# Attention of batch 1 by ranges of queries, with the scaling pass ahead of the mask and the turns a step later

**Trace summary.** How to read it: one execution, slowest core, us unless ns; L and a number is a source line. 1 busy time by engine, 2 the same in 40 slices (tenths; PEclk the granted TensorE clock), 3 DMA queues, 4 the chain that set the end, 5 groups by cost and what they waited for, 6 DMA issues and landing times.

```text
span 1253.8 us, 20215 instructions
## 1 busy us (share of the span) xinstructions
PE 1122.9 (90%) x7472; PEld 1065.0 (85%) x7472; DVE 577.1 (46%) x1233; ACT 565.6 (45%) x1042; POOL 580.4 (46%) x846
## 2 busy tenths in 40 slices
PE   4756566998989989979899799989999999999998
PEld 3645566998989979979899799989989898999997
DVE  4666655677767767767776111362111111111111
ACT  4554545665656656656565233463222222222221
POOL 5665656866646656656654222242323232323221
PEclk9676878999999999989999899999999999999999
DMA  3223223322122131121210401251010101010000
GB/s 97 78 74 96 87 83 102 104 60 90 56 78 64 56 104 50 55 90 62 83 42 20 145 1 51 93 187 33 1 51 1 51 1 51 1 51 1 26 1 25
DMA packets 51633, 75.23 MB, mean 60 GB/s; under 512 B 7760, under 2 KB 28752, under 8 KB 51536
## 3 DMA queue, kind: packets, MB, share of 16 engines
q1 hardware_dynamic: 51536, 73.95, 18.9%
HBM read 55.05 MB, written 18.87 MB: 59 GB/s over the span
## 4 chain that ended last, share of the span: by engine, by line
PE 74%; POOL 7%; DVE 5%; DMA 5%; issue 5%; ACT 4%; SPq 1%; DVEq 0%; ACTq 0%; POOLq 0%
PE h_ps L522 17%; PE s_ps L522 14%; PE y_ps L537 12%; PE t_ps L559 11%; PE o_ps L494 7%; PE o_ps L559 5%; PE t_ps L480 5%; PE s_ps L471 3%; DMA xc<-xs_lo 3%; DVE pt_lo L808 2%; DVE probs L795 2%; POOL wout_lo L381 1%; DVE probs L787 1%; POOL x_pair L376 1%; POOL win_lo L381 1%
## 5 line engine op out<-in xcount | busy, mean ns | idle before, releaser
L522 PE MATMUL h_ps<-xc,win_hi 128*128 128x256 f32 (+1 forms) x1152 | 242.8, 305 | 27.0 <-DMA xc<-xs_lo 27.0
L795 DVE SCALAR_TENSOR_TENSOR probs<-probs,thresh,expo 128x576 f32<-128x576 f32 x144 | 171.1, 1188 | 134.7 <-POOL thresh L364 97.3
L390 POOL TENSOR_TENSOR g_lo<-g,g_hi 128x384 fp32r<-128x384 f32 x96 | 97.2, 1012 | 284.0 <-ACT g_hi L681 284.0
L522 PEld LDWEIGHTS h_ps<-xc,win_hi 128*128 128x128 f32 x1152 | 188.5, 194 | 31.3 <-issue 28.3
L387 POOL TENSOR_TENSOR g_lo<-g,g_hi 128x256 fp32r<-128x256 f32 x144 | 106.7, 741 | 211.5 <-ACT g_hi L679 211.1
L522 PE MATMUL s_ps<-xc,win_hi 128*128 128x384 f32 (+1 forms) x768 | 179.2, 320 | 8.0 <-DMA xc<-xs_lo 8.0
L522 PE MATMUL h_ps<-xc,win_lo 128*128 128x256 f32 (+1 forms) x576 | 171.3, 297 | 0.0
L537 PE MATMUL y_ps<-g_hi,wout_hi 128*128 128x256 f32 x576 | 161.9, 281 | 3.7 <-POOL g_lo L387 3.7
L537 PE MATMUL y_ps<-g_hi,wout_lo 128*128 128x256 f32 x576 | 161.6, 281 | 0.0
L537 PE MATMUL y_ps<-g_lo,wout_hi 128*128 128x256 f32 x576 | 161.2, 280 | 0.0
L631 ACT ACTIVATE expo<-probs,neg_max 128x576 f32<-128x576 f32 x144 | 111.9, 777 | 98.2 <-DVE probs L787 97.9
(11 more groups left out here) (75 smaller groups left out, 2329.4 us busy)
## 6 DMA issues: line engine op xcount, KB each, us to landing
k_raw<-kT_dram SPq DMA_DIRECT2D x64, 144.0 KB, 2.8
v_raw<-v_dram SPq DMA_DIRECT2D x32, 160.0 KB, 2.5
q_raw<-qT_dram SPq DMA_DIRECT2D x32, 144.0 KB, 2.8
xs_hi<-x_hi SPq DMA_DIRECT2D x16, 288.0 KB, 2.1
xs_lo<-x_pair SPq DMA_DIRECT2D x16, 288.0 KB, 2.1
xc<-xs_hi SPq DMA_DIRECT2D x9, 512.0 KB, 4.4
xc<-xs_lo SPq DMA_DIRECT2D x9, 512.0 KB, 5.3
y<-stage_y SPq DMA_DIRECT2D x18, 256.0 KB, 2.2
```

The lines of the kernel that those rows point to most:

```text
L522: last = pe.matmul(h[:, 0:width], w[:, f, kb, :], x[:, part, kb, :], start=(kb == 0 and k == 0), stop=(kb == KB - 1 and k == 2))
L795: dve.scalar_tensor_tensor(p, p, thresh[:, u % 2:u % 2 + 1], expo[:], ALU.is_le, ALU.mult, accum_out=sums[:, u % 2:u % 2 + 1]).then_inc(ma ...
```

**Timings so far.**

- median of 3 runs: 1253.52 us
- the profiled execution's own time: 1255.57 us
- its span: 1253.8 us
- PE busy: 1122.9 us (90%)
- DVE busy: 577.1 us (46%)
- ACT busy: 565.6 us (45%)
- POOL busy: 580.4 us (46%)
- granted TensorE clock, mean: 0.948

**Reference program.**

```python
# q, k, v: 4 batches x 8 heads x 576 x 64; x: 2304 tokens x 512; both layers 512 -> 2048 -> 512
scores = scale * np.matmul(q, k.transpose(0, 1, 3, 2))
thresh = np.max(scores, axis=-1, keepdims=True) - tau
scores = np.where(scores >= thresh, scores, -1000000000.0)
attn = np.exp(scores - np.max(scores, axis=-1, keepdims=True))
attn = attn / (np.sum(attn, axis=-1, keepdims=True) + 1e-09)
x = np.matmul(attn, v)          # then laid out as tokens x 512
h = x @ w_in                    # first layer
x = (h * np.clip(h + 3.0, 0.0, 6.0) / 6.0) @ w_out
h = x @ w2_in                   # second layer
return (h - np.tanh(h)) @ w2_out
```

**Modification.** Pair by pair becomes a list of visits. The four pairs of batch 0 are visited twice, first for their first 256 queries ("low", 4 units), then for the other 320 ("high", 5 units); the other 12 pairs are visited once ("all", 9 units). It remains 144 units, and there are 20 visits. k and v of batch 0 are loaded and split in both of its visits. x leaves in 32 events (256 or 320 tokens of a pair), not 16. A hidden block stands in step SLOT[m]: the first in step 24, 32 blocks over 55 steps, and then 32 over 36. The last step is 147, and 93 blocks lie in the steps (96 before). probs has four buffers (three before), k_raw two (one before). Chunks of x are loaded and waited for by 128 features at a time. The split of the first layer's weights follows W1_ORDER.

On DVE the order of a step was mask(n), take_low(n-2), gate, take_scores(n+1), invert(n); it becomes gate, take_scores(n+1), invert(n-1), mask(n), take_low(n-2). Turns and P times V come one step later, and the contraction ends the step. Normalising stays on GpSimd, for unit n-1 in step n.

```diff
+SHAPES = {"low": (0, 1, 5, 6), "high": (2, 3, 4, 7, 8), "all": tuple(range(9))}
+VISITS = ([(p, "low") for p in range(4)] + [(p, "high") for p in range(4)]
+          + [(p, "all") for p in range(4, 16)])
...
+CHUNK = 16
+SLOT = ([24 + i * 55 // 32 for i in range(32)] + [79 + i * 36 // 32 for i in range(32)]
+        + [116 + i * 36 // 32 for i in range(32)])
+LAST_STEP = N + 3
+LOAD_X_AT = [21] + [SLOT[CHUNK * c - 1] + 1 for c in range(1, 6)]
+SLOT_AT = {n: m for m, n in enumerate(SLOT) if n <= LAST_STEP}
+LATE = len(SLOT_AT)
...
-            probs = sb("probs", [P, 3, PADDED])
+            probs = sb("probs", [P, 4, PADDED])
...
 # GpSimd
             for n in range(LAST_STEP + 1):
+                if n - 1 in Q_AT:
+                    pool.wait_ge(eps_added, min(n, N))
+                    q_lo(Q_AT[n - 1])
+                if n - 1 in K_AT:
+                    k_lo(K_AT[n - 1])
+                if n - 1 in V_AT:
+                    v_lo(V_AT[n - 1])
+                if n - 1 in W1_AT:
+                    split_w1(W1_AT[n - 1])
+                k = ENDING.get(n - 5)
+                if k in EVENT_OF:
+                    x_lo(EVENT_OF[k])
+                if n + 1 < N:
+                    threshold(n + 1)
+                if 0 <= n - 1 < N:
+                    normalize(n - 1)
+                if n in SLOT_AT:
+                    split_g(SLOT_AT[n])
                 if n < N:
                     add_eps(n)
...
 # TensorE
-            for n in range(LAST_STEP):
-                m = hidden_of(n)
+            for n in range(LAST_STEP + 1):
+                m = SLOT_AT.get(n)
                 if m is not None:
                     hidden(m)
                 if n + 1 < N:
                     score(n + 1)
-                m = contract_of(n)
-                if m is not None:
-                    contract(m)
-                k = ending_at(n - 2)
-                if k is not None:
-                    times_v(k)
-                if 0 <= n - 1 < N:
-                    turn(n - 1)
-
-            hidden(LATE)
-            hidden(LATE + 1)
-            for m in range(LATE, M1 + M2):
+                if 0 <= n - 2 < N:
+                    turn(n - 2)
+                if n - 3 in ENDING:
+                    times_v(ENDING[n - 3])
+                if m is not None and m >= 2:
+                    contract(m - 2)
+
+            for m in range(LATE - 2, M1 + M2):
...
 # ScalarE
             for n in range(LAST_STEP + 1):
...
+                m = SLOT_AT.get(n)
+                if n in TAKE_Y_AT:
+                    take_y(TAKE_Y_AT[n])
+                if m is not None:
+                    activate(m)
                 if 0 <= n - 2 < N:
                     take_turned(n - 2)
...
                 if m is not None:
                     round_g(m)
+                if n - 4 in ENDING:
+                    halve_o(ENDING[n - 4])
+                k = ENDING.get(n - 5)
+                if k in EVENT_OF:
+                    round_x(EVENT_OF[k])
+                if n in K_AT:
+                    k_hi(K_AT[n])
+                if n in Q_AT:
+                    q_hi(Q_AT[n])
+                if n in V_AT:
+                    v_hi(V_AT[n])
+                if n in W1_AT:
+                    round_w1(W1_AT[n])
                 if n + 1 < N:
                     exponentiate(n + 1)
...
 # DVE
             take_scores(0)
             for n in range(LAST_STEP + 1):
+                if n in TAKE_Y_AT:
+                    take_y(TAKE_Y_AT[n])
+                if n in SLOT_AT:
+                    gate(SLOT_AT[n])
+                if n + 1 < N:
+                    take_scores(n + 1)
+                if 0 <= n - 1 < N:
+                    invert(n - 1)
                 if n < N:
                     mask(n)
                 if 0 <= n - 2 < N:
                     take_low(n - 2)
-                m = hidden_of(n)
-                if m is not None:
-                    gate(m)
-                if n + 1 < N:
-                    take_scores(n + 1)
-                if n < N:
-                    invert(n)
-                k = ending_at(n - 3)
-                if k is not None:
-                    add_o(k)
-                c, t = divmod(n - FIRST_MOE, CHUNK_STEPS)
-                if 1 <= c <= MIXED and t == 0:
-                    take_y(c - 1)
+                if n - 4 in ENDING:
+                    add_o(ENDING[n - 4])
```

More of the change, by code:

```diff
@@ new lines, with group_before, starts_group, units_of @@
+UNIT = [(v, w) for v, (_, shape) in enumerate(VISITS) for w in SHAPES[shape]]
+N = len(UNIT)
+GROUP = []
+for u, (v, w) in enumerate(UNIT):
+    if u + 1 == N or UNIT[u + 1][0] != v or GROUP_OF[UNIT[u + 1][1]] != GROUP_OF[w]:
+        GROUP.append((u, v, GROUP_OF[w]))
+ENDING = {u: k for k, (u, _, _) in enumerate(GROUP)}
+def group_before(u):
+    return sum(1 for end, _, _ in GROUP if end < u)
+def starts_group(u):
+    return u == 0 or u - 1 in ENDING
+def units_of(head):
+    v, side = divmod(head, 2)
+    return [u for u, (vv, w) in enumerate(UNIT) if vv == v and (w == TAIL_W or (w > TAIL_W) == bool(side))]
@@ new lines @@
+HEADS_SEEN = 2 * len(VISITS)
+FIRST_UNIT = [units_of(h)[0] for h in range(HEADS_SEEN)]
+LAST_UNIT = [units_of(h)[-1] for h in range(HEADS_SEEN)]
+LAST_GROUP = [max(k for k, (_, v, grp) in enumerate(GROUP) if v == h // 2 and grp // 2 == h % 2)
+              for h in range(HEADS_SEEN)]
+X_EVENT = [(VISITS[v][0], grp % 2, k) for k, (_, v, grp) in enumerate(GROUP) if grp >= 2]
+EVENT_OF = {k: e for e, (_, _, k) in enumerate(X_EVENT)}
+CHUNK = 16
+SLOT = ([24 + i * 55 // 32 for i in range(32)] + [79 + i * 36 // 32 for i in range(32)]
+        + [116 + i * 36 // 32 for i in range(32)])
@@ new lines @@
+LAST_STEP = N + 3
+LOAD_X_AT = [21] + [SLOT[CHUNK * c - 1] + 1 for c in range(1, 6)]
+SLOT_AT = {n: m for m, n in enumerate(SLOT) if n <= LAST_STEP}
+LATE = len(SLOT_AT)
+TAKE_Y_AT = {SLOT[m] + 1: m // CHUNK - 1 for m in range(CHUNK + 1, LATE, CHUNK)}
+W1_ORDER = sorted(range(32), key=lambda j: SLOT[j] if j < 16 else SLOT[j - 14])
+W1_STEP = [1 + 2 * i if i < 11 else 23 + (i - 11) * 5 // 4 for i in range(32)]
+W1_AT = {n: i for i, n in enumerate(W1_STEP)}
+W1_RANK = {j: i for i, j in enumerate(W1_ORDER)}
@@ L28, in program @@
+K_AT, Q_AT, V_AT = {}, {}, {}
+for h in range(2, HEADS_SEEN):
+    end = LAST_UNIT[h - 2]
+    K_AT[end] = h
+    Q_AT[end + (VISITS[h // 2 - 1][1] == "all")] = h
+    V_AT[GROUP[LAST_GROUP[h - 2]][0] + 4] = h
+V_AT[1], V_AT[3] = 0, 1
 def program(nc, batches, qT, kT, v, tau, w1_in, w1_out, w2_in, w2_out, out):
@@ L137, in program @@
         x_hi_done, x_lo_done, x_stored = sem("x_hi_done"), sem("x_lo_done"), sem("x_stored")
-        x_loaded = [sem("x_loaded_even"), sem("x_loaded_odd")]
+        x_loaded = [[sem(f"x_loaded{p}_{kb}") for kb in range(KB)] for p in range(2)]
         w1_loaded = [sem("w1_loaded0"), sem("w1_loaded1")]
@@ L177, in h_bank, with tokens, last_event @@
             return (s_ps[:, 0, :], s_ps[:, 1, :], h_ps[:])[m % 3]
+        def tokens(pair, part):
+            start = SEQ * (pair // PER_BATCH) + 256 * part
+            return slice(start, start + (320 if part else 256))
+        def last_event(c, kb):
+            return max(e for e, (pair, part, _) in enumerate(X_EVENT) if pair % PER_BATCH == kb
+                       and tokens(pair, part).start < CH * (c + 1) and tokens(pair, part).stop > CH * c)
         def w1_hi_lo(j):
@@ L184, in w1_hi_lo, with q_columns, q_dmas @@
             return hi[:, f], lo[:, f]
+        def q_columns(h):
+            v, side = divmod(h, 2)
+            shape = VISITS[v][1]
+            if side == 0:
+                return {"low": slice(0, 256), "high": slice(256, SEQ), "all": slice(0, SEQ)}[shape]
+            return {"low": slice(B_TAIL + TAIL, B_TAIL + TAIL + 256), "high": slice(B_TAIL, B_TAIL + 320),
+                    "all": slice(B_TAIL, B_TAIL + SEQ)}[shape]
+        def q_dmas(h):
+            return 4 if h % 2 and VISITS[h // 2][1] != "low" else 2
+        Q_LOADED = [16 * sum(q_dmas(g) for g in range(h + 1)) for h in range(HEADS_SEEN)]
         def xc_of(c):
-            if c == MIXED + 1:
+            if c in (6, 8):
                 return xc2[:, 1, :, :, 0:CH]
@@ L197, in load_q @@
                     sp.wait_ge(q_ready, h)
+                head, shape = 2 * VISITS[h // 2][0] + h % 2, VISITS[h // 2][1]
                 for half in (slice(0, HD), slice(HD, P)):
-                    if h % 2:
-                        sp.dma_start(q_raw[half, 0:TAIL], qT[h, :, A_TAIL:SEQ]).then_inc(q_loaded, 16)
-                        sp.dma_start(q_raw[half, TAIL:SEQ], qT[h, :, 0:A_TAIL]).then_inc(q_loaded, 16)
-                    else:
-                        sp.dma_start(q_raw[half, :], qT[h]).then_inc(q_loaded, 16)
+                    if shape == "low":
+                        sp.dma_start(q_raw[half, 0:256], qT[head, :, 0:256]).then_inc(q_loaded, 16)
+                    elif h % 2:
+                        first = 256 if shape == "high" else 0
```

(84 more changed lines are left out.)

280 lines of the change are left out of this document (94 added, 186 removed).

**Estimate beforehand.** The prediction took TensorE to bound steps with a block (4.7 us) and DVE the others (3.6 us): 631 us, with start and waits 640 us. Replacing about 715 us of 1253.5 and adding 8 us gave about 1186 us, range 1150 to 1220.

**Effect.** The kernel now needs 0.96% more time.

The kernel after took 1265.48 us (median of 6 runs, 1262.45 to 1269.7), the kernel before 1253.98 us beside it (1250.94 to 1254.86). The ratio is 1.0096, 95% interval 1.0072 to 1.0119: 11.5 us slower. The forecast was 1186 us, with 1150 to 1220 us as its range.

The account below looks back on a forecast made before the run.

Parts of the forecast that it names:

- the sum: Whole kernel: 1253.5 - 715 + 640 + 8 = about 1186 us, old stretch of steps replaced by new, three blocks passed to the end.
- steps without a block take about 3.6 us: Steps holding no first-layer block: bound by DVE alone at about 3.6 us each, 54 of them.
- the estimate of the old stretch: Steps of the kernel before: 41 x 4.8 + 108 x 4.9, less the thin ends, about 715 us.
- The ring on DVE: Steps before 41: mask waits for exponential, exponential for scaling, scaling behind previous mask and low half; 3.6 us and some hand-overs.
- The row that it quoted: Profile row on the masking pass: 23.9 us of idle time before it in 100 us, 1.1 us a step.
- on queues and engines with room: First layer's early start: loads and splits of k and v for four more visits find room on queues and engines.
- the strongest way to the other side: Steps before 79 stay at 5 us and over: splits and threshold queue on GpSimd, mask stretched; about 1262 us; slower: 0.05.
- The tail: Last 353 us of the kernel, 99% busy: don't shrink; three blocks pass there, adding 8 us.
- The price of a step with a block: Steps with a first-layer block: bound by TensorE at 4.7 us, 2.0 us attention and 2.7 us block with contraction.
- the forecast's prices: Steps with a block cost 4.7 us, the others about 3.6 us: 93 x 4.7 + 54 x 3.6 = 631 us.
- Scores, turns and P times V: TensorE's attention work: stays the same in number.

**Why the prediction was wrong.**

**What was foreseen.** The kernel was to become 68 us faster: a step without a block of the first layer would be bound by DVE alone at 3.6 us, a step with one by TensorE at 4.7 us. It became 11.5 us slower.

**The main cause of the slowdown was not in the sum: the starts of the chunks.** The first layer takes its input in chunks of 16 blocks, and all six chunks of this stretch go through one buffer, so that a load can start only when the last block of the chunk before has been read. Then the load stands in SyncE's queue behind a load of k and mostly one of q as well: in one case read closely the buffer was free at 452.3 us and the load went out at 461.9 us. The kernel before leaves two steps free behind each chunk; the new steps leave one behind four of five. TensorE waited up to 7.42 us at a time, 27.4 us in all, with scores and turns behind the waiting block. With two or three free steps behind each chunk and nothing else edited, that wait was 5.5 us and the kernel took 1246.87 us against 1265.48 us: 18.6 us less, ratio to before 0.993 (0.9901 to 0.9959). The trace of after shows the same by itself: where its steps do leave two free, before step 116, TensorE waits 0.71 and 0.88 us. More than the whole loss of 11.5 us is this one choice of steps.

The kernel before waited as long for its chunks, 27.0 us, because it loads each part of a chunk as a whole. So the choice of steps took back a gain. In the medians of the runs: the split loads alone, put into the kernel before, gave 8.8 us; the new order of stages on top gave 4.6 us, and the visits by ranges and the early start, with the gaps kept, cost 4.6 us, both with intervals that overlap; the missing gaps cost 18.6 us. That adds up to 9.8 us slower, of 11.5 us measured.

**Wrong: "steps without a block take about 3.6 us".** This is the step of the sum that carried the forecast gain. In the first 24 steps, which have no block, a step took 4.56 us, and 4.30 us before: (4.56 - 3.6) x 24 = 23 us missed there. The limit was put at DVE, but DVE was busy only 68.8 us of these 109.4 us (63%), and GpSimd, which the sum left out, 90.5 us, or 3.8 us a step, its waits for DVE's mask included. In steps 24 to 79 the sum gave 32 x 4.7 + 23 x 3.6 = 233 us and the trace has 257 us, and in steps 79 to 143 it gave 56 x 4.7 + 8 x 3.6 = 292 us and the trace has 310 us. Together that is 65 us, of the 79 us between forecast and result; the waits for chunks lie in the second and third of these stretches. The other 14 us are not split up here; in them is the estimate of the old stretch, put at 715 us from steps of 4.8 and 4.9 us. Both were read too long. The window from 100 to 200 us holds the wait for the first chunk (6.58 us, up to 197.7 us), and up to step 41 a step took 4.37 us; the window from 300 to 700 us runs 20 us past the last mask, at 679.4 us, and from step 41 on a step took 4.78 us.

**The ring on DVE was removed, but it was not what held the step.** The prediction took the mask's idle time for a wait for the exponential. The row that it quoted names GpSimd's threshold, and not the exponential, as the releaser of 18.8 of 23.9 us. In the new order the mask's idle time fell from 134.7 to 7.6 us, and TensorE's waits only changed their name: from 76.3 us for the low half of the turned block to 71.8 us for normalising and 8.9 us for the low half. A unit goes over four engines' queues, and in each the engine's own order decides. Two chains bear on the step: mask, epsilon, splits, threshold, normalising, turn; and turn, P times V, high half, low half, next turn. Normalising moved to ScalarE gave 1250.19 us with 54.2 us of waits for it there; the threshold moved to DVE gave 1252.03 us. With both GpSimd operations out of the chain (normalising left out) the first 24 steps took 4.02 us each, with P times V cut to a fifth as well 3.77 us, with the cut alone 4.48 us. So GpSimd's share is the first limit, at 4.56 us; the ring through P times V is the second, 0.54 us beneath it; and with both shortened the step is 0.25 us shorter again, still not 3.6 us. These three kernels ran once each, but the same first 24 steps in two kernels gave 4.56 and 4.54 us. An earlier start of the first layer brings little while a step costs about as much with a block as without one: 144 steps stay, and about as many of them hold a block as before (93, and 96). This is an argument from the table of steps; no run changed the start alone.

**Half right: "on queues and engines with room" for the extra visits.** From 100 to 200 us GpSimd was busy for 92.1 us (61.2 before). Its extra busy time was 82 us (662.7 against 580.4): the threshold took 583 ns and not 283, 43 us in all, and most of the rest is the splits of the four extra visits. This is the strongest way to the other side that the prediction named, at about 1262 us, with 5% for "slower". As a mechanism it was there, in part: up to step 24 the kernel with the extra visits came 7.0 us later than the one without (121.13 and 114.14 us at mask 24, 4.56 and 4.18 us a step). But the steps before 79 took 4.56 and 4.68 us, not 5 us and over, and the mask was not stretched further: 1131 ns in the mean, and 1188 before. With gaps behind the chunks, and all the visits and the early start kept, the whole kernel is 4.6 us from the one with neither (1246.87 and 1242.26 us), with intervals that overlap. So that this way names a time so near to 1265 us is luck: the greater part came from the chunks, which it did not name.

**Right, or nearly.** The tail stayed as it was, 353.0 of 353 us busy. The price of a step with a block came out in one kernel only: with the new order of stages but the old visits and the old steps of the blocks, steps 79 to 116 took 4.54 us each, and the forecast's prices give 4.6 us for their 33 blocks in 37 steps. In the kernel after itself they took 5.01 us, and with the gaps 4.83 us. Scores, turns and P times V kept their number and durations.

**What stays open.** With gaps behind the chunks, steps 79 to 116 take 4.83 us, with the old visits and steps of the blocks 4.54, though 32 and 33 blocks lie in them. From 380 to 540 us the granted clock is 0.94 in the one and 0.99 in the other; why was not tried. Whether double buffering of the turned block would free the second chain wasn't tried either, nor was a chunk's load placed ahead of the loads of k and q.

**What to carry to other kernels.**

When a ring of waits is cut, look at who waits in the trace of the engine that fills the time, here TensorE, and count the next longest ring before taking the ideal step: this unit crosses four in-order queues, and has rings at 4.56, 4.02 and perhaps 3.77 us a step. An engine's busy time per step is a first test: here DVE had 2.9 us and GpSimd 3.8 us in a step of 4.56 us. Where one buffer is loaded again between blocks of work, the free steps behind its last reader are part of the design; a new schedule that evens out the work must keep them, or hide the load in a second buffer. And in an in-order engine, try first what the others wait for, even where it has to be waited for: contraction and P times V ahead of the turn cost 35.5 us here.

**What the runs showed of the hardware.**

GpSimd and DVE hold each other up. From the timeline of after, first DVE, then GpSimd (POOL), 300 to 312 us:

```profile
301.62 0.80 DVE L833 SCALAR_TENSOR_TENSOR probs<-probs,thresh,expo 128x576 f32<-128x576 f32 x1
...
308.63 2.01 DVE L833 SCALAR_TENSOR_TENSOR probs<-probs,thresh,expo 128x576 f32<-128x576 f32 x1
```

```profile
301.73 0.85 POOL L422 TENSOR_SCALAR thresh<-neg_max,consts 128x1 f32<-128x1 f32 x1 [0.68 <-DVE probs L825]
...
308.60 1.43 POOL L399 TENSOR_TENSOR qq<-q_raw,qq 64x576 fp32r<-64x576 f32 x1
...
310.13 0.67 POOL L422 TENSOR_SCALAR thresh<-neg_max,consts 128x1 f32<-128x1 f32 x1
```

A threshold of one element per row that starts 0.1 us behind the mask ends 0.16 us behind it, after 0.85 us, where it took 0.28 us in the mean before. It is so throughout: in after, 84 thresholds start while a mask runs and take 0.80 us in the mean, and the other 60 take 0.28 us. The 19 masks that meet no GpSimd instruction take 0.80 us each. A mask that starts 0.03 us behind a split of 1.43 us takes 2.01 us and not 0.80. With the threshold on DVE, normalising bore the wait instead: 1073 ns in the mean and not 798. The Trainium skill, SBUF — State Buffer, section "SBUF: two separate sides", says of the port pair that DVE and GpSimd share that it is an exclusive lock, "not a bandwidth split", and that a DVE instruction with two SBUF inputs takes it against a GpSimd one that reads SBUF. The mask is such an instruction (probs and expo), and the trace agrees: the two spans nearly add up, 2.01 us for a mask of 0.80 us behind the last 1.40 us of the split.

A DMA of this stretch took 0.43 to 0.60 us on SyncE's queue, so that the eight parts of a chunk take 461.92 to 465.77 us to go out. In the kernel before, which has free steps behind each chunk, splitting the load gave 8.8 us all the same, and the wait for chunks fell from 27.0 to 16.5 us, as the block starts with the first part.
